# A fused attention and mixture kernel: the order of GpSimd's residue splits and block copies at a block's end, and the dealing of the copies

## The edit

POOL's copies of the last moved unit of a block are cut in two halves. The `x_lo` of the next block's first token tile is computed ahead of the first half, that of the second token tile between the halves. POOL waits for its own `x_low` semaphore after each. ScalarE does `split_x` of the second token tile before `keep(n)` of the last tile instead of after it. The 16 blocks of a unit are dealt 8 (POOL), 4 (VectorE), 4 (ScalarE) instead of 6, 6, 4, for all moved units, and POOL counts its semaphore twice per unit.

```diff
-    BY_POOL = [(0, 0), (1, 1), (2, 2), (3, 3), (0, 1), (1, 0)]
-    BY_DVE = [(0, 2), (2, 0), (0, 3), (3, 0), (1, 2), (2, 1)]
-    BY_ACT = [(1, 3), (3, 1), (2, 3), (3, 2)]
+    BY_POOL = [(0, 0), (1, 1), (2, 2), (3, 3), (0, 1), (1, 0), (2, 3), (3, 2)]
+    BY_DVE = [(0, 2), (2, 0), (0, 3), (3, 0)]
+    BY_ACT = [(1, 3), (3, 1), (1, 2), (2, 1)]
...
-                        pe.wait_ge(moved_by_pool, units_moved(v))
+                        pe.wait_ge(moved_by_pool, 2 * units_moved(v))
...
                 late = b >= 1 and at in (4, 5)
+                if u == UNITS - 1 and b + 1 < NB and not urgent:
+                    split_x(b + 1, i)
                 if not late:
                     keep(n)
-                if u == UNITS - 1 and b + 1 < NB and not urgent:
-                    split_x(b + 1, i)
...
-            split_x_low(0)
             for v in range(UNITS * NB):
-                if not by_turning(v):
-                    move(v)
-                if v % UNITS == UNITS - 1 and v // UNITS + 1 < NB:
-                    pool.wait_ge(moved_by_pool, units_moved(v))
-                    split_x_low(v // UNITS + 1)
+                b, u = v // UNITS, v % UNITS
+                if by_turning(v):
+                    continue
+                ahead = u == UNITS - 2 and b + 1 < NB
+                if ahead:
+                    pool.wait_ge(moved_by_pool, 2 * units_moved(v) - 2)
+                    split_x_low(b + 1, 0)
+                    pool.wait_ge(x_low, T0[b + 1] + 1)
+                move(v, BY_POOL[:half]).then_inc(moved_by_pool, 1)
+                if ahead:
+                    pool.wait_ge(moved_by_pool, 2 * units_moved(v) - 1)
+                    split_x_low(b + 1, 1)
+                    pool.wait_ge(x_low, T0[b + 1] + 2)
+                move(v, BY_POOL[half:]).then_inc(moved_by_pool, 1)
```

More of the change, by code:

```diff
@@ L1060, in load_unit @@
                 elif kind == "staged":
-                    sp.wait_ge(moved_by_pool, units_moved(count))
+                    sp.wait_ge(moved_by_pool, 2 * units_moved(count))
                     sp.wait_ge(moved_by_dve, units_moved(count))
@@ L1614, in turn_blocks @@
                 if i == 0 and was is not None:
-                    dve.wait_ge(moved_by_pool, units_moved(was))
+                    dve.wait_ge(moved_by_pool, 2 * units_moved(was))
                     dve.wait_ge(moved_by_dve, units_moved(was))
@@ L1763, in _, with split_x_low, move @@
             pool.memset(ones[:, :], 1.0).then_inc(ones_set, 1)
[L1764 to L1772, removed]
+            def split_x_low(b, i):
+                pool.wait_ge(x_high, T0[b] + i + 1)
+                for batch, s, rows, o in tokens_of((T0[b] + i) * P, P):
+                    at = slice(i * P + o, i * P + o + rows)
+                    last = pool.tensor_tensor(x_lo[:, :, at], xraw[:, batch * DK:(batch + 1) * DK, s:s + rows], x_hi[:, :, at].bitcast(F32), ALU.subtract)
+                last.then_inc(x_low, 1)
+            def move(v, blocks):
                 pool.wait_ge(staged_made, tiles_staged(BLOCKS[0] * v + 1))
@@ L1776, in move @@
                     pool.wait_ge(z_made, pairs_made(v - len(MOVED_AT)))
-                for a, c in BY_POOL:
+                for a, c in blocks:
                     last = pool.tensor_copy(block_out(v, a, c), block_in(v, a, c))
-                last.then_inc(moved_by_pool, 1)
-            split_x_low(0)
+                return last
+            half = len(BY_POOL) // 2
+            for i in range(BLOCKS[0]):
+                split_x_low(0, i)
             for v in range(UNITS * NB):
-                if not by_turning(v):
-                    move(v)
-                if v % UNITS == UNITS - 1 and v // UNITS + 1 < NB:
-                    pool.wait_ge(moved_by_pool, units_moved(v))
-                    split_x_low(v // UNITS + 1)
+                b, u = v // UNITS, v % UNITS
[12 more added lines that the diff above has]
+                move(v, BY_POOL[half:]).then_inc(moved_by_pool, 1)
             pool.wait_ge(z_made, PAIRS_H * NB)
```

## What the kernel has to compute

```python
logits = x @ w_gate                      # 2304 x 8, then 8 rounds of row and column scaling -> P
for e in range(8):
    h = np.maximum(x @ w1[e], 0.0)       # 2304 x 1024
    out += P[:, e:e + 1] * (h @ w2[e])   # 2304 x 512
# second mixture: logits2 = out @ phi (32 slots), softmax over tokens and over slots,
# slot inputs d.T @ out, a small MLP per expert, and c @ slot_out
```

## Where the time went without the edit

| | |
|---|---|
| time of the profiled execution | 1672.04 us |
| its span | 1670.1 us |
| granted TensorE clock, mean | 0.984 |
| busy: PE / DVE / ACT / POOL | 1607.3 / 1284.8 / 995.5 / 859.0 us |
| DVE block copies (line 1627) | 804, mean 389 ns |
| ACT block copies (line 1442) | 536, mean 414 ns |
| DVE residue splits of the weights (line 1563) | 288, mean 1219 ns |

### One profiled run, no edit

One profiled execution on the slowest core, in us unless ns is written; L12 is line 12 of the kernel. 1 busy time (PEld: TensorE's weight loads), 2 busy tenths in 40 slices (PEclk: granted clock), 3 DMA queues, 4 the chain that ended last, 5 costly groups with the idle time before them and its releaser, 6 DMA issues.

```text
span 1670.1 us, 32531 instructions
## 1 busy us (share of the span) xinstructions
PE 1607.3 (96%) x12349; PEld 1202.8 (72%) x12349; DVE 1284.8 (77%) x2079; ACT 995.5 (60%) x1686; POOL 859.0 (51%) x1123
## 2 busy tenths in 40 slices
PE   9999999999999998999999999999999999999967
PEld 7888888888877776776776767767767677667424
DVE  6777677777764697997997989979979889799201
ACT  4444455444547676776776767767767667677101
POOL 3888888888840254444544444435435535345000
PEclk9999999999999999999999999999999999999989
DMA  9642231322008454444544544545545445465998
GB/s 283 183 86 45 50 80 45 79 52 44 29 2 290 138 167 150 154 156 135 166 155 138 167 151 143 164 128 166 165 127 167 152 142 164 157 234 180 417 428 358
DMA packets 158251, 260.44 MB, mean 156 GB/s; under 512 B 46656, under 2 KB 65984, under 8 KB 153792
## 3 DMA queue, kind: packets, MB, share of 16 engines
q1 hardware_dynamic: 158096, 258.37, 48.3%
HBM read 252.71 MB, written 10.88 MB: 158 GB/s over the span
## 4 chain that ended last, share of the span: by engine, by line
PE 52%; DVE 9%; DMA 3%; issue 2%; POOL 2%; ACT 1%; DVEq 0%; SPq 0%; POOLq 0%
PE ring L1225 38%; PE ring L1283 4%; PE ring L1248 4%; DVE h_t L1627 3%; DMA wring<-in_moe_w_dram 3%; DVE w_lo L1563 3%; DVE h_t L1618 2%; POOL h_t L1778 2%; PE ring L1133 1%; PE ring L1144 1%; PE ring L1345 1%; POOL x_split L1769 1%; ACT w_hi L1450 1%; PE ring L1423 0%; PE ring L1231 0%
## 5 line engine op out<-in xcount | busy, mean ns | idle before, releaser
L1225 PE MATMUL ring<-w_hi,x_split 128*128 128x512 f32 x2304 | 751.3, 399 | 30.0 <-POOL x_split L1769 30.0
L1778 POOL COPY h_t<-h_t 32x256 f32<-32x256 f32 x804 | 433.9, 540 | 576.0 <-DVE h_t L1618 548.1
L1225 PEld LDWEIGHTS ring<-w_hi,x_split 128*128 128x128 f32 x2304 | 437.7, 190 | 167.9 <-POOL x_split L1769 31.9
L1225 PE MATMUL ring<-w_lo,x_split 128*128 128x512 f32 x1152 | 454.8, 395 | 0.0
L1563 DVE TENSOR_TENSOR w_lo<-w_raw,w_hi 128x1024 fp32r<-128x1024 f32 x288 | 350.9, 1219 | 40.5 <-ACT w_hi L1450 40.1
L1627 DVE COPY h_t<-h_t 32x256 f32<-32x256 f32 x804 | 313.0, 389 | 13.3
L613 POOL TENSOR_TENSOR acc<-acc,pt 128x576 f32<-128x576 f32 x210 | 297.4, 1416 | 28.1
L1450 ACT ACTIVATE w_hi<-w_raw 128x1024 fp32r<-128x1024 f32 x288 | 301.8, 1051 | 0.2
L1442 ACT ACTIVATE h_t<-h_t 32x256 f32<-32x256 f32 x536 | 222.2, 414 | 88.6 <-DVE h_t L1618 82.6
L535 DVE TENSOR_REDUCE neg_part<-ring 116x2 f32<-116x768 f32 (+1 forms) x240 | 229.3, 958 | 44.3 <-PE ring L316 24.9
L1225 PEld LDWEIGHTS ring<-w_lo,x_split 128*128 128x128 f32 x1152 | 219.2, 190 | 42.1
(11 more groups left out here) (213 smaller groups left out, 1730.1 us busy)
## 6 DMA issues: line engine op xcount, KB each, us to landing
w_raw<-in_moe_w_dram SPq DMA_DIRECT2D x288, 512.0 KB, 3.4
wring<-in_moe_w_dram SPq DMA_DIRECT2D x18, 1024.0 KB, 7.2
wring<-in_moe_w_dram SPq DMA_DIRECT2D x6, 2048.0 KB, 19.4
xraw<-in_moe_w_dram SPq DMA_DIRECT2D x6, 2048.0 KB, 21.2
q_raw<-in_q_dram SPq DMA_DIRECT2D x32, 288.0 KB, 5.8
v_raw<-in_v_dram SPq DMA_DIRECT2D x16, 576.0 KB, 4.8
k_raw<-in_k_dram SPq DMA_DIRECT2D x30, 288.0 KB, 7.4
hring<-in_moe_w_dram SPq DMA_DIRECT2D x3, 2048.0 KB, 21.0
```

Of the source, the lines that this page charges most:

```text
L1225: last = pe.matmul(h_ps[n % BANKS][:, :], a[:, k, toks], w[:, k, :], start=(k == 0 and m == 0), stop=(k == DK - 1 and m == 2))
L1778: last = pool.tensor_copy(block_out(v, a, c), block_in(v, a, c))
```

## On the chip

Run time went down by 2.8%.

The changed kernel takes 1625.28 us (median of 5 runs, 1624.98 to 1625.98) against 1673.08 us (1670.05 to 1675.05): a ratio of 0.9716, 95% interval 0.9702 to 0.9731. It is 47.8 us faster.

The account below looks back on a forecast made before the run. TensorE bounds the stage, waiting 30.0 us for POOL's x_lo at eight block changes; about 3.4 us back in each makes 27 us, VectorE's lighter load a microsecond at most: 1646.5 us, range 1642 to 1656.

Parts of the forecast that it names:

- The step that names what bounds the stage: TensorE's matmuls run without a gap except at eight changes of block, waiting 30.0 us in all for POOL's x_lo.
- 3.4 of 3.75 us: At each of eight changes of block, about this much of TensorE's wait for POOL's x_lo comes back.
- 1.27 to 2.27 us: Durations of POOL's x_lo split, putting the first one's end at 876.2 to 877.2, with TensorE free for it at 877.33.
- 27 us: Total gain at the eight changes of block, from about 3.4 us of TensorE's wait coming back in each.
- a microsecond at most: Gain from VectorE losing two copies per unit, since TensorE hardly waits for VectorE.
- The feared way to a slower kernel: Eight POOL copies delay VectorE's transposes and weight splits: 0.3 us in 134 units, 40 us, about 1686 us; slower 0.04.

## Afterwards

### Why the prediction was right in kind and too small

The forecast was 1646.5 us (1642 to 1656); the kernel took 1625.28 us. It was 21 us short, above all because it left out a term, TensorE's clock, which was worth 11.5 us.

The step that names what bounds the stage, TensorE waiting 30.0 us in all for POOL's `x_lo` at eight changes of block, held. With `x_lo` moved ahead of and between POOL's copies, and the copies still dealt 6, 6, 4, the kernel took 1629.61 us against 1671.17 us, and the idle time for `x_lo` was down to 0.4 us: 41.6 of the gain of 46 to 48 us. The estimate that "3.4 of 3.75 us" come back per change was cautious; in the changed kernel the whole 3.75 came back, because `x_lo` took 1.29 us, the low end of the 1.27 to 2.27 us that the forecast allowed, and the first one was ready 0.8 us before it was wanted, the second 1.2 us. That is 3 us of the miss.

The step that failed is the sum "27 us" for the changes of block: it priced a pause of TensorE at its length, and put the clock at nothing without a reason. At seven of the eight pauses of 3.6 to 4.6 us the granted clock fell from 2.4 to 1.2 GHz, and most matmuls of the next block's first tile ran 0.43 us apart in place of 0.23. With the pause left as long but filled with 15 matmuls on spare operands, the kernel before took 1659.64 us and not 1671.17: the clock alone is worth 11.5 us. The 30.0 us of pause and 11.5 us of clock make 41.5 us, and the order alone brought 41.6. That they meet so closely is luck: the idle time is counted from modelled ends of matmuls, and from start to start the eight pauses are 32.0 us, of which the order alone left 1.1 us. The trace of before did hint at the clock: matmuls of one form with a median of 389 ns and a longest of 796 (in the changed kernel the longest is 504). Their mean of 399 ns is a weak sign, since it is 395 ns with no slow stretch at all.

The step "a microsecond at most" for VectorE's two copies less was mis-sized. The new deal alone took 1667.9 us, 3.3 us faster than before, and on top of the new order it brought 1629.61 down to 1625.3 us, 4.3 us. With the new order and the old deal TensorE's weight loads and matmuls waited 5.6 us for VectorE's `w1_lo` (4.7 us in the kernel before, all of it ahead of weight loads); with the new deal they don't wait for it at all. The idle column of the matmuls, 0.0 for `w1_lo`, didn't show this: late weights show ahead of the weight loads and in the starts of the matmuls.

The feared way to a slower kernel, POOL's eight copies holding VectorE up in every unit, didn't come: VectorE's weight splits took 1226 ns where they had taken 1219, and POOL's copies 562 ns where they had taken 540.

The main cause of the measured outcome is thus the removed pause of TensorE at the eight changes of block, 30.0 us of idle time and 11.5 us of lower clock after it; about 4 us are the new deal. These three make 46 us, against 45.9 where the kernel before took 1671.17 us (in the runs of the experiments) and 47.8 where it took 1673.08. In the two profiled executions the first mixture alone went from 997.3 to 950.2 us, 47.1 us less: 32.0 us of pauses from start to start, 12.0 us of clock by the kernel with the filled pause, and the rest, 3 us, the new deal.

### What to carry to other kernels

When one engine's work for the next stage stands in its queue behind work for the last one, look at when its inputs were ready, and put it there in the queue. Price a pause of TensorE by its length and by the matmuls after it: compare their longest duration with the median, and look at the granted clock of the stretches behind the pause. Filling the pause with matmuls that nobody needs tells the two terms apart in one run; here it was itself a gain, 11.5 us, with the pause as long as before.

### What was not expected of the hardware

With the new deal alone, two copies more in POOL's queue didn't lengthen TensorE's wait behind them, since the same edit took work off VectorE, which feeds POOL: 0.94 us more copying, begun 0.98 us earlier.

The time of a group of eight POOL copies comes in steps, by how many of VectorE's weight splits fall in it. The timeline of the changed kernel:

```profile
847.71 4.51 POOL L1777 COPY h_t<-h_t 32x256 f32<-32x256 f32 x8 [3.03 <-DVE h_t L1618]
848.52 1.22 DVE L1563 TENSOR_TENSOR w_lo<-w_raw,w_hi 128x1024 fp32r<-128x1024 f32 x1 [0.87 <-ACT w_hi L1450]
...
853.96 1.23 DVE L1563 TENSOR_TENSOR w_lo<-w_raw,w_hi 128x1024 fp32r<-128x1024 f32 x1
854.01 5.42 POOL L1777 COPY h_t<-h_t 32x256 f32<-32x256 f32 x8 [1.79 <-DVE h_t L1618]
...
857.94 1.23 DVE L1563 TENSOR_TENSOR w_lo<-w_raw,w_hi 128x1024 fp32r<-128x1024 f32 x1 [0.30 <-ACT w_hi L1450]
```

One split falls in the first group (4.51 us; the next begins at 852.14, when the last copy is already running), two in the second (5.42 us), and a group with none, at 872.91, took 3.48 us: about 1 us for each split. The groups of one split and of two also have four of VectorE's own copies beside them, and the groups of none have not, but the trace parts the two: of POOL's 1072 copies 181 last over 0.6 us, and each of them runs beside a split, while none of the 479 that run beside VectorE's copies alone does. The splits take 1.22 and 1.23 us, 0.05 us more than the shortest in the trace (1.18 us). The Trainium skill, "SBUF — State Buffer", "SBUF: two separate sides", has the two engines share a pair of ports by an exclusive lock: a VectorE operation with two inputs in SBUF, or a GpSimd operation that reads SBUF, holds it for the whole instruction if it starts first. The steps agree with it, but no run here tried it by itself.
